# Numbering the scratch rows of two routed layers by partition first, and reordering the work around the second router

### Which function is being tuned?

```python
def reference(...):                      # B, H, S, D = 4, 8, 576, 64
    x = attention(q, k, v, M_prev, z_prev, beta)        # (2304, 512)
    return _moe2_ref(_moe_ref(x, ...), ...)

def _moe_ref(x, w_skip, w_gate, w1, w2):                # E, F = 8, 1024
    do_compute = x @ w_skip > 0
    xc = x[do_compute]
    logits = xc @ w_gate
    e_idx = np.argmax(logits, axis=1)
    gate_w = softmax(logits)[e_idx]
    out = x.copy()
    out[do_compute] = xc + gate_w * (relu(xc @ w1[e_idx]) @ w2[e_idx])

def _moe2_ref(x, expert_emb, tau, w1, w2):
    logits = (x / |x|) @ (expert_emb / |expert_emb|).T / tau
    e_idx = np.argmax(logits, axis=1)
    out = softmax(logits)[e_idx] * (relu(x @ w1[e_idx]) @ w2[e_idx])
```

### Which lines change?

Row p of block j had number j*128 + p in x_mid and lg_mid; now it has number p*20 + j. The store and the load of lg_mid so have 128 pieces of 720 B where there were 2560 of 36 B. The formula of ids follows, and batch_of and out_ids are worked out from the old numbers. The table of block numbers, id_hot[..., 0, :], is made by VectorE ahead of the row tables, where GpSimd made it. In layer one the row tables are made by four operations over five blocks each, where there were 20. SyncE waits for the gates of layer two to be stored before it loads the 13th expert's weights.

```diff
@@ -167,6 +167,7 @@
         tab = [sb(f"tab{n}", [P, E + 1], i32) for n in range(2)]
 
         ids = [sb(f"ids{n}", [P, MAXUS[n] + 3], u32) for n in range(2)]
+        batch_of = sb("batch_of", [P, MAXU])
         id_blocks = sb("id_blocks", [P, max(MAXUS)])
         lrow_last = sb("lrow_last", [P, E + 1])
         past_last = sb("past_last", [P, 1], u32)
@@ -492,7 +493,7 @@
                 sp.wait_ge(added, p + 2)
                 b, g = divmod(p, PB)
                 cols = slice(g * 2 * D, (g + 2) * 2 * D)
-                sp.dma_start(x_mid[b * NT * P:(b + 1) * NT * P, cols].rearrange("(i p) c -> p i c", p=P),
+                sp.dma_start(x_mid.rearrange("(p t) c -> p t c", t=J)[:, b * NT:(b + 1) * NT, cols],
                              x[:, b * NT:(b + 1) * NT, cols]).then_inc(x_stored, 16)
 
             for p in range(NP):
@@ -517,7 +518,7 @@
 
                 total = sp.value_load(tab[0][0:1, E:E + 1], min_val=E, max_val=MAXUS[0] - 1)
                 sp.wait_ge(rows_stored, total * 32 + 16 + LG_STORES)
-                sp.dma_start(lg2[:, :, :], lg_mid.rearrange("(j p) c -> p j c", p=P)).then_inc(lg2_loaded, 16)
+                sp.dma_start(lg2[:, :, :], lg_mid.rearrange("(p t) c -> p t c", t=J)).then_inc(lg2_loaded, 16)
 
 
             sp.wait_ge(mem_done, 2 * NP)
@@ -539,6 +540,8 @@
                     if following < 2 * E:
                         end = sp.value_load(tab[l][0:1, e + 1:e + 2], min_val=1, max_val=MAXUS[l] - 1)
                         sp.wait_ge(y_done[l], end)
+                        if l == 0 and e == E - 1:
+                            sp.wait_ge(gates_stored, 32)
                         if l == 0 and e < E - 1:
 
                             sp.wait_ge(xrow_loaded[l], end * 16 + 32)
@@ -574,7 +577,7 @@
             pool.sem_inc(wr_cleared, 1)
             link(pool.iota(block_of[:, :], [[P, J]], base=-int(FAR), channel_multiplier=0,
                            allow_small_or_imprecise_dtypes=True))
-            link(pool.iota(row_of[:, :], [[1, 1]], base=0, channel_multiplier=1, allow_small_or_imprecise_dtypes=True))
+            link(pool.iota(row_of[:, :], [[1, 1]], base=-P, channel_multiplier=1, allow_small_or_imprecise_dtypes=True))
             link(pool.iota(row_idx[:, :], [[1, U]], base=0, channel_multiplier=0,
                            allow_small_or_imprecise_dtypes=True))
             link(pool.memset(out_ids[:, :], int(FAR)))
@@ -621,9 +624,6 @@
 
             for l in range(2):
 
-                pool.wait_ge(units_made[l], 1)
-                pool.tensor_tensor(id_hot[l][:, :, 0, :], in_unit[l], block_of[:, :].unsqueeze(2).to_broadcast([P, J, MAXUS[l]]),
-                                   ALU.mult).then_inc(blocks_named[l], 1)
                 if l == 0:
                     pool.wait_ge(x_stored, X_STORES)
                 else:
@@ -637,7 +637,7 @@
 
                     pool.wait_ge(lg2_made, 1)
                     pool.wait_ge(r_squared, J)
-                    pool.dma_start(lg_mid.rearrange("(j p) c -> p j c", p=P), lg2[:, :, :]).then_inc(rows_stored, 16)
+                    pool.dma_start(lg_mid.rearrange("(p t) c -> p t c", t=J), lg2[:, :, :]).then_inc(rows_stored, 16)
 
                 def gather_next(u):
 
@@ -766,7 +766,7 @@
                 else:
                     act.wait_ge(last_stored, 16)
                 act.wait_ge(r_summed[l], 1)
-                act.dma_start(x_mid.rearrange("(j p) c -> p j c", p=P)[:, :, C:C + 2], gate_pairs[:, :, :]).then_inc(gates_stored, 16)
+                act.dma_start(x_mid.rearrange("(p t) c -> p t c", t=J)[:, :, C:C + 2], gate_pairs[:, :, :]).then_inc(gates_stored, 16)
 
                 act.wait_ge(units_made[l], 1)
                 nc.scalar.activation(id_hot[l][:, :, 1, :], in_unit[l], ACT.Copy, scale=row_of[:, 0:1]).then_inc(rows_named[l], 1)
@@ -1058,26 +1058,37 @@
                                         row_idx[:, 0:MAXUS[l]].unsqueeze(1).to_broadcast([P, J, MAXUS[l]]),
                                         ALU.is_equal).then_inc(units_made[l], 1)
                 rlink(nc.vector.scalar_tensor_tensor(lo[:, :], hi[:, :], -n, pos[:, :], ALU.mult, ALU.add))
-                for j in range(J):
-                    nc.vector.tensor_scalar(row_hot[l][:, j, :], row_idx[:, 0:UNIT[l]], lo[:, j:j + 1], None,
-                                            ALU.is_equal).then_inc(hots_made[l], 1)
+                dve.wait_ge(units_made[l], 1)
+                nc.vector.tensor_tensor(id_hot[l][:, :, 0, :], in_unit[l], block_of[:, :].unsqueeze(2).to_broadcast([P, J, MAXUS[l]]),
+                                        ALU.mult).then_inc(blocks_named[l], 1)
+                if l == 0:
+                    for j in range(0, J, NT):
+                        nc.vector.tensor_tensor(row_hot[0][:, j:j + NT, :],
+                                                lo[:, j:j + NT].unsqueeze(2).to_broadcast([P, NT, UNIT[0]]),
+                                                row_idx[:, 0:UNIT[0]].unsqueeze(1).to_broadcast([P, NT, UNIT[0]]),
+                                                ALU.is_equal).then_inc(hots_made[0], NT)
+                else:
+                    for j in range(J):
+                        nc.vector.tensor_scalar(row_hot[1][:, j, :], row_idx[:, :], lo[:, j:j + 1], None,
+                                                ALU.is_equal).then_inc(hots_made[1], 1)
 
                 of_unit = slice(0, UNIT[l])
                 dve.wait_ge(sorted_[l], 1)
-                rlink(nc.vector.tensor_scalar(id_blocks[of_unit, 0:MAXUS[l]], sort_ps[l][:, 0:MAXUS[l]], FAR, None, ALU.add))
-                nc.vector.tensor_tensor(ids[l][of_unit, 1:MAXUS[l] + 1], id_blocks[of_unit, 0:MAXUS[l]],
-                                        sort_ps[l][:, MAXUS[l]:2 * MAXUS[l]], ALU.add).then_inc(ids_ready[l], 1)
+                rlink(nc.vector.tensor_scalar(id_blocks[of_unit, 0:MAXUS[l]], sort_ps[l][:, 0:MAXUS[l]], 1.0 / P, FAR / P + J * P,
+                                              ALU.mult, ALU.add))
+                nc.vector.scalar_tensor_tensor(ids[l][of_unit, 1:MAXUS[l] + 1], sort_ps[l][:, MAXUS[l]:2 * MAXUS[l]], float(J),
+                                               id_blocks[of_unit, 0:MAXUS[l]], ALU.mult, ALU.add).then_inc(ids_ready[l], 1)
 
                 total = dve.value_load(tab[l][0:1, E:E + 1], min_val=E, max_val=MAXUS[l] - 1)
                 dve.wait_ge(ids_ready[l], 1)
                 if l == 1:
-                    of_ids = ids[1][:, 1:MAXU + 1]
-                    rlink(nc.vector.tensor_scalar(out_ids[:, 1:MAXU + 1], of_ids, float(NT * P), None, ALU.is_ge))
+                    at, batch = id_blocks[:, 0:MAXU], batch_of[:, :]
+                    rlink(nc.vector.tensor_scalar(at, sort_ps[1][:, 0:MAXU], FAR, None, ALU.add))
+                    rlink(nc.vector.tensor_scalar(batch, at, float(NT * P), None, ALU.is_ge))
                     for b in range(2, B):
-                        rlink(nc.vector.scalar_tensor_tensor(out_ids[:, 1:MAXU + 1], of_ids, float(b * NT * P),
-                                                             out_ids[:, 1:MAXU + 1], ALU.is_ge, ALU.add))
-                    rlink(nc.vector.scalar_tensor_tensor(out_ids[:, 1:MAXU + 1], out_ids[:, 1:MAXU + 1], -float(NT * P - S),
-                                                         of_ids, ALU.mult, ALU.add))
+                        rlink(nc.vector.scalar_tensor_tensor(batch, at, float(b * NT * P), batch, ALU.is_ge, ALU.add))
+                    rlink(nc.vector.scalar_tensor_tensor(at, sort_ps[1][:, MAXU:2 * MAXU], float(P), at, ALU.add, ALU.add))
+                    rlink(nc.vector.scalar_tensor_tensor(out_ids[:, 1:MAXU + 1], batch, -float(NT * P - S), at, ALU.mult, ALU.add))
 
                 dve.wait_ge(xrow_loaded[l], 16)
                 if l == 1:
```

### What did one profiled run look like?

How to read it: one execution, slowest core, us unless ns; L and a number is a source line. 1 busy time by engine, 2 the same in 40 slices (tenths; PEclk the granted TensorE clock), 3 DMA queues, 4 the chain that set the end, 5 groups by cost and what they waited for, 6 DMA issues and landing times.

```text
span 736.7 us, 13720 instructions
## 1 busy us (share of the span) xinstructions
PE 674.8 (92%) x4974; PEld 479.4 (65%) x4974; DVE 254.2 (35%) x749; ACT 262.3 (36%) x715; POOL 147.2 (20%) x142
## 2 busy tenths in 40 slices
PE   5999999999999948999923999999999999999993
PEld 3666666666666635666612777677667767776771
DVE  4666766776675672333336000010010001000100
ACT  4776666767665382333320111111111111111110
POOL 4112132221211013333321111111111111111111
PEclk9999999999999968999965899999999999999998
DMA  6457476565521705999975010101576010101100
GB/s 131 95 157 175 111 213 161 129 170 160 141 62 49 255 11 172 393 384 382 374 240 193 29 43 29 43 18 39 193 294 254 11 43 22 37 29 37 33 23 14
DMA packets 108974, 98.44 MB, mean 134 GB/s; under 512 B 76616, under 2 KB 81752, under 8 KB 108928
## 3 DMA queue, kind: packets, MB, share of 16 engines
q1 hardware_dynamic: 97088, 86.89, 37.0%
q0 software_dynamic: 5200, 10.58, 4.8%
q10 hardware_dynamic: 6640, 0.34, 0.6%
HBM read 89.82 MB, written 12.62 MB: 139 GB/s over the span
## 4 chain that ended last, share of the span: by engine, by line
PE 85%; DMA 6%; DVE 3%; issue 2%; ACT 2%; POOLq 0%; POOL 0%; ACTq 0%; DVEq 0%
PE out_ps L1436 20%; PE pS L1423 16%; PE out_ps L1254 8%; PE ring L1227 6%; PE pS L1193 6%; PE ring L1423 5%; PE out_ps L1467 4%; PE pS L1447 3%; PE pS L1213 3%; PE ring L1265 2%; PE ring L1384 2%; DMA lg_mid<-lrow,past_ids 2%; PE ring L1174 2%; DMA x_mid<-gate_pairs 1%; PE ring L1275 1%
## 5 line engine op out<-in xcount | busy, mean ns | idle before, releaser
L1436 PE MATMUL out_ps<-w,probs 128*128 128x512 f32 x272 | 119.5, 592 | 0.0
L814 ACT ACTIVATE probs<-pS 128x256 f32<-128x256 f32 x66 | 25.4, 385 | 235.1 <-PE pS L1423 235.1
L1423 PEld LDWEIGHTS pS<-probs,w 128*128 128x128 f32 x816 | 95.6, 195 | 8.7 <-issue 7.7
L1423 PE MATMUL pS<-probs,w 128*128 128x128 f32 x816 | 95.8, 278 | 0.7 <-ACT probs L780 0.7
L1436 PEld LDWEIGHTS out_ps<-w,probs 128*128 128x128 f32 x272 | 50.4, 190 | 56.9 <-issue 56.9
L702 ACT COPY pT<-ring 128x384 f32<-128x384 f32 (+2 forms) x128 | 58.0, 493 | 71.6 <-PE ring L1227 70.7
L1149 DVE TENSOR_SCALAR pT<-out_ps,this_gate 128x512 f32<-128x512 f32 x22 | 16.5, 750 | 191.2 <-PE out_ps L1436 191.2
L726 ACT ACTIVATE probs<-pS,nmax 128x128 f32<-128x128 f32 (+3 forms) x128 | 66.1, 532 | 3.7 <-DVE nmax L930 2.7
L930 DVE TENSOR_REDUCE nmax<-pS 128x2 f32<-128x256 f32 (+1 forms) x64 | 51.2, 821 | 45.1 <-PE pS L1201 35.1
L613 POOL DMA_INDIRECT probs<-x_mid,next_ids x34 | 34.0, 1000 | 146.2 <-PE ring L1384 134.3
L1254 PE MATMUL out_ps<-pT,w 128*64 128x128 f32 (+3 forms) x896 | 60.6, 271 | 0.8 <-DVE w L921 0.8
(11 more groups left out here) (231 smaller groups left out, 899.0 us busy)
## 6 DMA issues: line engine op xcount, KB each, us to landing
w<-in_moe_w_dram SPq DMA_DIRECT2D x104, 512.0 KB, 8.7
x<-in_moe_w_dram SPq DMA_DIRECT2D x24, 512.0 KB, 9.5
x_mid<-x SPq DMA_DIRECT2D x8, 640.0 KB, 5.8
w<-in_q_dram SPq DMA_DIRECT2D x32, 128.0 KB, 2.5
w<-in_v_dram SPq DMA_DIRECT2D x32, 128.0 KB, 2.5
w<-in_k_dram SPq DMA_DIRECT2D x30, 128.0 KB, 2.5
probs<-x_mid,next_ids POOLq DMA_INDIRECT x34, 3.4
w<-in_q_dram SPq DMA_DIRECT2D x16, 32.0 KB, 2.6
```

Source lines behind the costliest of these rows:

```text
L1423: last = nc.tensor.matmul(h_ps[f // 2][:, f % 2 * U:(f % 2 + 1) * U], w1_sb[n][:, c, f * P:(f + 1) * P], xT[:, c, :], start=c == 0, stop=c ...
L1436: last = nc.tensor.matmul(y_ps[:, :], hT[:, f, :], w2_sb[n][:, f, :], start=f == 0, stop=f == FC - 1)
```

### How long did it take before?

| | us |
|---|---|
| median of three runs | 738.23 |
| the profiled execution | 738.4, its span 736.7 |
| TensorE busy | 674.8 (92%) |
| VectorE / ScalarE / GpSimd busy | 254.2 / 262.3 / 147.2 |
| attention and first router, up to the first gather | 0 to 275.7 |
| layer one's units and the second router, up to the first gather | 275.7 to 399.8 |
| layer two's units | 399.8 to the end |

### What did the forecast say?

The change acts at the two routers, where TensorE idles; both layers behind them are TensorE-bound and keep their work. Terms of +1.6 - 0.9 - 0.8 = -0.1 us gave 738.0 us, range 735.0 to 740.5.

### What happened to the run time?

Change in run time: -0.18%.

The changed kernel took 736.75 us (median of 22 runs, 735.15 to 738.7) against 738.18 us for the kernel before, run beside it (736.4 to 740.11): a ratio of 0.9982, with a 95% interval of 0.9974 to 0.9990. It is 1.4 us faster, less than 0.3%. The profiled execution took 737.99 us, its span 736.2 us, so it is one of the slower runs and shows only 0.5 us of the gain; I compare stages by it, and the size of the whole by the medians.

The account below looks back on a forecast made before the run.

Parts of the forecast that it names:

- The load of the logits: Second router: the load of lg2 falls from 3.45 us in 2560 pieces to about 2.1 with 128, 1.3 less.
- The gate store: Second router: 9.85 us beside the 13th expert's weights, 4.7 undisturbed; only 0.9 of the 5 us saved counts.
- The first gather beside the weights: Start of layer two: the gather meets the delayed weights and takes 6.5 us instead of 3.39, costing 3.1 more.
- The block table on VectorE: Second router: the table stands ahead of ids on VectorE and costs about 0.7 us.
- The first router: Row tables fall from 4.46 to about 1.6 us, block table adds 1.0, TensorE's 20 matmuls set the pace; ids 0.9 earlier.
- The shorter logits store: Layer one: frees second gather and fifth expert's weights, worth 0.3 us at the gather and perhaps 0.5 in scatters.
- The sum: Whole kernel: second router +1.6 us, first router -0.9, shorter store -0.8, together -0.1 us, no measurable change.

### Why was the prediction right, and which of its terms were off?

The forecast was 738.0 us, called no change that can be measured, in a range of 735.0 to 740.5; the kernel took 736.75 us, 0.18% less than before (0.9982, interval 0.9974 to 0.9990). So the change is about as small as forecast, but 22 runs of each kernel do show it. The main cause of this small gain: the first gather of layer two starts 4.45 us earlier, and most of that is lost again because this gather now runs beside the 13th expert's weights and takes 6.7 us instead of 3.4. Of the 4.45 us, 1.75 come from the first router and layer one, 1.6 from the quick load of the logits, 0.9 from the gate store, which no longer lands last, and 0.2 from the row list of the second router. Two kernels show that it is the weights: with the wait for the gates taken out the gather took 3.5 us and the kernel 734.9 us (0.9963 of the kernel before), and with the weights held until the gather had landed it took 3.6 us and the kernel 732.8 us (0.9942).

Point by point:

- **The load of the logits.** With 128 pieces instead of 2560 I expected 1.3 us less; it fell from 3.45 to 1.85 us, 1.6 less. Right.
- **The gate store.** It was expected to fall from 9.85 us to 4.7 without the weights beside it, of which only 0.9 us would count, as ids was ready 0.9 us before the gates landed. It fell to 5.4 us, and the first gather now waits for ids. Right in the main: the size was 0.7 us off, but of the 4.45 us that the store gained some 3.5 were hidden and worth nothing, as said.
- **The first gather beside the weights.** Expected 6.5 us, measured 6.7. Right, and the largest single term of the sum, but with some luck: I scaled it from a median of 5.6 us that I took for gathers beside weight loads, and that row held all 15 gathers. Four of them, at the start of layer two, had a median of 3.4 us, and the ten between 286 and 376 us, beside loads, one of 6.0. The Trainium skill, page "DMA: Bandwidth & Descriptors", section "Queues, rings and completion order", says that each DMA engine takes turns between the queues it has work for, a packet at a time; the trace agrees in that a small gather takes twice as long, and is not stopped until the 4 MB are through: it landed at 402.1 us, and the weights, under way since 391.2 us, kept the DMA engines full until 404.
- **The block table on VectorE.** Expected to push ids 0.7 us back in the second router. This step failed: from the gates' reciprocal to ids took 8.91 us after the change and 9.12 before. VectorE had stood still while GpSimd made that table: its first row-table operation took 1.68 us in layer one and 1.10 us in layer two, beside GpSimd's 1.69 and 1.09 us, and 0.24 to 0.25 us once the table was moved, as a kernel with only that table moved showed. The table costs VectorE 1.10 and 0.72 us and saves it 1.44 and 0.85. The sign that I missed stood in the profile before: twenty like operations in 4.46 us, one of them of 1.68 us.
- **The first router.** Expected 0.9 us earlier, measured 1.4 us. The VectorE terms were near: the row tables fell from 4.46 to 1.69 us (1.6 expected), and the block table put them off by 1.01 us (1.0 expected), which leaves 1.76 us. What was mis-sized is TensorE behind them: I took some 1 us off because its 20 matmuls would set the pace. They took 1.69 us where they had followed the row tables for 2.96, and their end put ids off by only 0.3 us more than before: VectorE waited 0.67 us for them, against 0.37.
- **The shorter logits store.** I counted it as a gain of 0.8 us in layer one, since it frees the second gather and the fifth expert's weights. In the profile layer one gained some 0.35 us (its last scatter came 1.75 us earlier, its first gather 1.4), less than two profiles of the same code differ by there, and what freeing those weights does I had the wrong way round. With the new numbering alone the weights, freed 5.5 us earlier, set off 0.9 us ahead of the second gather of layer one; it took 6.6 us instead of 4.8, layer one ended 1.15 us later and the kernel took 738.7 us (1.0015, interval 1.0005 to 1.0026). With one wait that held those weights until the second gather had landed, the same kernel took 735.85 us (0.9980, interval 0.9971 to 0.9988). In the changed kernel the earlier row list lets the second gather go 0.7 us ahead of the weights, and it lands in about 4 us, before TensorE is ready for it. So the parts of the change do not add up: the tables alone measured 0.9996 and the numbering alone 1.0015, but both together, without the wait for the gates, 0.9963. The tables keep the numbering from losing.
- **The sum.** The first router and layer one were to bring 1.7 us and brought 1.75, which is luck: 0.5 us more in the one and some 0.45 less in the other. The second router was to give back 1.6 us of it; it gave back 0.6. The difference is the block table, 0.9 us, and the load, 0.3, less 0.2 in the gather. So TensorE starts layer two 1.14 us earlier instead of 0.1, and in the profile 0.7 us of that were lost to its clock, which the forecast left out.

The clock, then. In the profiles TensorE's granted clock is 0.50, its lower level of 1.2 GHz, over the idle stretch from 376 to 404 us, before and after the change, and rises to 1.00 between 409.0 and 409.5 us in both, although the first matmul of layer two came at 405.10 us before and at 403.96 after. So the changed kernel runs more of its matmuls at the lower level: the first 48 of layer two took 8.25 us, where they took 7.52 before (48 of the same at a granted clock of 1.00 take 5.36), and 0.7 of the 1.14 us were gone behind them. Over the eight kernels profiled here these 48 took 7.00 to 8.25 us, and all that follows them took 324.0 to 324.1 us in every one. The profiles differ, then, only in when layer two starts and in these 48 matmuls.

What stays open: what decides the moment at which the clock rises was not tried. The parts do not sum by their medians either: the tables alone measured 0.9996 (0.9984 to 1.0007) although their profiled run showed layer two starting 3 us earlier, and its runs lay 4 us apart. And the wait for the gates was never put into the kernel before by itself. TensorE in those stretches, before and then after: stretch in us, its length, busy us and matmuls, granted clock, DMA share, GB/s.

```profile
376.00:404.00 28.00, 6.84 (x53) 0.50 0.59 178
404.00:412.00 8.00, 7.32 (x46) 0.68 0.12 34
412.00:424.00 12.00, 12.00 (x64) 1.00 0.07 22
...
408.50:409.00 0.50, 0.50 (x4) 0.50 0.00 0
409.50:410.00 0.50, 0.50 (x7) 1.00 0.00 0
```

```profile
376.00:404.00 28.00, 6.16 (x46) 0.50 0.49 162
404.00:412.00 8.00, 8.00 (x48) 0.66 0.15 46
412.00:424.00 12.00, 12.00 (x64) 1.00 0.08 22
...
408.50:409.00 0.50, 0.50 (x4) 0.50 0.00 0
409.50:410.00 0.50, 0.50 (x6) 1.00 0.00 0
```

### What carries over to other kernels?

A wait that moves a big load off one small transfer moves it onto the next one: find which of the small transfers ends last, here the first gather and not the gate store, and hold the load until that one has landed. Before counting on work given to GpSimd as free, look at the slowest single operation of VectorE beside it, not at the mean of the group. When a shortened transfer releases something big, ask what that meets: the new numbering alone made this kernel slower until the weights it released were held for 4 us.

### What did the runs show of the hardware?

VectorE's bf16 TENSOR_SCALAR with one input tensor did not get through while GpSimd ran a tensor_tensor on SBUF: 1684 ns beside one of 1694, 1099 beside one of 1088, and 235 to 251 ns alone. The Trainium skill, page "GPSIMD Engine Reference", section "Specifications", says that GpSimd shares its SBUF interfaces with VectorE and contends with instructions in a two-port mode or with two SBUF inputs; the trace agrees that the two engines contend, with the durations above, and shows that here the VectorE operation lasted as long as the whole GpSimd one; in which mode it ran no run here shows.

An indirect gather of 128 rows of 2 KB took 3.3 to 3.6 us alone and 6.7 us beside a 4 MB load. A store of 2560 pieces of 8 bytes took 4.3 to 5.4 us alone and 8.9 to 10.3 us beside it. The same 90 KB of logits took 3.3 to 3.5 us to load in 2560 pieces and 1.8 to 1.9 us in 128; to store, 6.9 to 7.5 and 2.0 to 2.2 us.
